# Eight slots of a fused convolution and gated MLP, taken in twos on TensorE

## The edit

The down products that stood after each of the slots 0 to 7 are put after every second one: two up blocks follow each other, and then come the halves of both. Slot 8 takes three halves and slot 9 one; slots 10 and 11 are as before. Where the row tiles exchange banks inside such a block (slots listed in `AHEAD`), half 0 of the newer slot is put ahead of half 1 of the older. The signals `bank_left` and the waits on it follow that order, with a wait for `down_done` beside the second one. The number and the shapes of the matmuls stay the same. At the end of the last group the order is changed in the same way.

```diff
--- before.py
+++ after.py
@@ -70,9 +70,25 @@
 
 
 
-RUNS_IN_SLOT = [(((-4, 1), (-3, 0)), ((-3, 1), (-2, 0))), (((-2, 1), (-1, 0)), ((-1, 1),)), (), (((0, 0),),)] + [
-    (((k, 1), (k + 1, 0)),) for k in range(8)]
-LAST_RUNS = (((8, 1), (9, 0)), ((9, 1), (10, 0)), ((10, 1), (11, 0)), ((11, 1),))
+
+
+RUNS_IN_SLOT = [
+    (),
+    (((-3, 0), (-4, 1)), ((-3, 1), (-2, 0)), ((-1, 0), (-2, 1)), ((-1, 1),)),
+    (),
+    (((0, 0),),),
+    (),
+    (((1, 0), (0, 1)), ((1, 1), (2, 0))),
+    (),
+    (((3, 0), (2, 1)), ((3, 1), (4, 0))),
+    (((5, 0), (4, 1)), ((5, 1),)),
+    (((6, 0),),),
+    (((6, 1), (7, 0)),),
+    (((7, 1), (8, 0)),),
+]
+LAST_RUNS = (((9, 0), (8, 1)), ((9, 1), (10, 0)), ((11, 0), (10, 1)), ((11, 1),))
+
+AHEAD = (1, 3, 5, 9, 11)
 OUT_SLOT = 1
 RING = 4
 
@@ -446,16 +462,20 @@
 
                 p = (i + 2 * half + 2 * (j % 2)) % GT
                 part, width = (hid_lo[j % RING], D) if low else (hid_hi[j % RING], 2 * D)
-                if enters and half == 1:
-                    pe.wait_ge(bank_left, GT * slot(n, j) + 2 * (i + 1))
+                turned = j if half == 1 else j - 1
+                if enters and (half == 0) == (turned + 1 in AHEAD) and turned >= 0:
+                    pe.wait_ge(bank_left, GT * slot(n, turned) + 2 * (i + 1))
+                    if turned in AHEAD and i == 1:
+                        pe.wait_ge(down_done, slot(n, turned))
                 for rows, t in ((LOWER, p), (UPPER, (p + 2) % GT)):
                     last = nc.tensor.matmul(down_ps[:, t, 0:width], part[rows, t * P:(t + 1) * P],
                                             down_w[rows, j, 0:width], start=enters and (j, half) == (0, 0),
                                             stop=leaves and (j, half) == (MT - 1, 1))
-                    if leaves and half == 0:
-                        last.then_inc(bank_left, 1)
-                if leaves and half == 1 and i == 1:
-                    last.then_inc(down_done, 1)
+                    closes = leaves and half == 1 and i == 1
+                    if closes and rows == UPPER:
+                        last.then_inc(down_done, 1)
+                    elif leaves and (half == 0) != (j + half in AHEAD):
+                        last.then_inc(bank_left, 2 if closes else 1)
 
             def down(run):
```

## What the kernel has to compute

```python
w = softmax(weight_gen, axis=-1)                   # (4, 4096, 8 heads, 7 taps)
x = einsum('bshk,bskhg->bshg', w, x_unfolded)      # 7 rows back in time, 24 channels a head
x = x.reshape(16384, 192)
g = x @ w_gate                                     # (192, 1536)
silu = g * (1.0 / (1.0 + np.exp(-g)))
val = x @ w_val
out = silu * val @ w_out                           # (1536, 192)
```

## Where the time went without the edit

| what | value |
|---|---|
| time, median of 3 runs (lowest to highest) | 1304.2 us (1304.16 to 1304.49) |
| the profiled execution's own time | 1303.31 us |
| its span | 1301.5 us |
| TensorE matmuls busy | 1271.7 us, 98% of the span |
| VectorE busy | 974.5 us, 75% |
| ScalarE busy | 644.2 us, 49% |
| share of TensorE in the chain that ended last | 93% |
| granted TensorE clock, mean | 0.997 of full speed |

### One profiled run, no edit

How to read it: one execution, slowest core, us unless ns; L and a number is a source line. 1 busy time by engine, 2 the same in 40 slices (tenths; PEclk the granted TensorE clock), 3 DMA queues, 4 the chain that set the end, 5 groups by cost and what they waited for, 6 DMA issues and landing times.

```text
span 1301.5 us, 33485 instructions
## 1 busy us (share of the span) xinstructions
PE 1271.7 (98%) x13467; PEld 1115.1 (86%) x13467; DVE 974.5 (75%) x1398; ACT 644.2 (49%) x1136; POOL 18.6 (1%) x29
## 2 busy tenths in 40 slices
PE   5899999999999999999999999999999999999998
PEld 3788888888888888898889988888888888888887
DVE  6978777777777786877878777787788777777743
ACT  6455546445555446454455454554455454544552
POOL 3200000000000000000000000000000000000000
PEclk8999999999999999999999999999999999999999
DMA  9110001110101110011101011101011100110000
GB/s 307 37 44 21 37 32 44 44 44 15 44 32 44 44 45 14 32 44 44 44 14 44 32 45 44 44 14 43 33 44 44 41 17 32 44 44 13 14 14 13
DMA packets 13162, 53.46 MB, mean 41 GB/s; under 512 B 1488, under 2 KB 4560, under 8 KB 12880
## 3 DMA queue, kind: packets, MB, share of 16 engines
q1 hardware_dynamic: 13008, 51.25, 11.1%
HBM read 38.66 MB, written 12.58 MB: 39 GB/s over the span
## 4 chain that ended last, share of the span: by engine, by line
PE 93%; DVE 1%; issue 1%; ACT 0%; DVEq 0%
PE ps L404 56%; PE ps L452 32%; PE ps L405 4%; DVE hid L725 1%; PE ps L375 1%; ACT silu L575 0%; DVE stat L704 0%; DVE out_sb L689 0%; ACT out_half L565 0%; DVE hid_lo L682 0%; DVE attn_main L662 0%; DVE stat L708 0%; DVE attn_tail L663 0%; DVE stat L706 0%; DVEq L724 0%
## 5 line engine op out<-in xcount | busy, mean ns | idle before, releaser
L575 ACT ACTIVATE silu<-ps 128x512 f32<-128x512 f32 x384 | 230.0, 599 | 607.1 <-PE ps L404 607.0
L725 DVE TENSOR_TENSOR hid<-ps,silu 128x512 f32<-128x512 f32 x384 | 264.7, 689 | 299.0 <-PE ps L405 220.2
L452 PE MATMUL ps<-down_w,hid_hi 64*128 64x384 f32 x3072 | 469.2, 356 | 0.0
L452 PE MATMUL ps<-down_w,hid_lo 64*128 64x192 f32 x3072 | 395.5, 252 | 0.0
L452 PEld LDWEIGHTS ps<-down_w,hid_lo 64*128 64x128 f32 x3072 | 295.3, 187 | 15.6
L452 PEld LDWEIGHTS ps<-down_w,hid_hi 64*128 64x128 f32 x3072 | 291.5, 184 | 11.8
L682 DVE TENSOR_TENSOR hid_lo<-hid,hid_hi 128x512 fp32r<-128x512 f32 x384 | 262.5, 684 | 0.1
L558 ACT CAST hid_hi<-hid 128x512 fp32r<-128x512 f32 x384 | 234.9, 612 | 4.2 <-DVE hid L725 4.2
L651 DVE TENSOR_TENSOR prod<-slab,probs 128x768 f32<-128x768 f32 x192 | 184.7, 963 | 4.5 <-POOL slab L342 0.4
L404 PE MATMUL ps<-xt_hi,up_hi 64*128 64x512 f32 x384 | 155.6, 405 | 9.7 <-DVE hid L725 8.5
L405 PE MATMUL ps<-xt_hi,up_hi 64*128 64x512 f32 x384 | 155.7, 405 | 0.0
(11 more groups left out here) (82 smaller groups left out, 2671.8 us busy)
## 6 DMA issues: line engine op xcount, KB each, us to landing
slab<-in_x SPq DMA_DIRECT2D x30, 960.0 KB
out<-out_sb SPq DMA_DIRECT2D x32, 384.0 KB, 2.3
probs<-in_weight_gen SPq DMA_DIRECT2D x1, 3136.0 KB, 10.8
slab<-in_x SPq DMA_DIRECT2D x2, 840.0 KB
up_raw<-in_moe_w_gate SPq DMA_DIRECT2D x12, 96.0 KB, 5.9
up_raw<-in_moe_w_val SPq DMA_DIRECT2D x12, 96.0 KB, 5.8
down_raw<-in_moe_w_out SPq DMA_DIRECT2D x1, 1152.0 KB, 8.0
probs<-in_weight_gen SPq DMA_DIRECT2D x1, 448.0 KB, 4.0
```

What stands on the lines that cost most here:

```text
L452: last = nc.tensor.matmul(down_ps[:, t, 0:width], part[rows, t * P:(t + 1) * P], down_w[rows, j, 0:width], start=enters and (j, half) == ( ...
L575: nc.scalar.activation(silu[j % 2][:], gate_ps[bank(par, j)], ACT.Silu).then_inc(silu_done, 1)
L725: nc.vector.tensor_tensor(hid[j % RING][:], value_ps[bank(par, j)], silu[j % 2][:], ALU.mult).then_inc(hid_done, 1)
```

## A guess before measuring

TensorE was taken to bound the kernel: 1304.2 + 8.9 (turns) - 2.8 (switches) - 2.5 (waits for hid) = 1307.8 us. The forecast was 1307.5 us, 1300 to 1314 in 8 of 10 cases.

## Timing with the edit

The edit cost 1.2% of the run time.

The changed kernel takes 1319.34 us (median of 5 runs, 1318.75 to 1319.89) where the kernel before takes 1304.2 us: a ratio of 1.0119, with a 95% interval of 1.0108 to 1.013. It is 15.1 us slower. The span of the profiled execution went from 1301.5 to 1318.1 us.

The account below looks back on a forecast made before the run.

Parts of the forecast that it names:

- the four added bank exchanges inside blocks: Row tiles exchanging banks with no up block between: six a group instead of two, about 0.07 us each, +8.9 us over 31 groups.
- the order of the two parts: At a turn, the entering pass follows the leaving one at the same distance, so the order was not seen to shorten the wait.
- TensorE's waits for hid: 8.5 us in all, many at the up block after slot 8; 2.5 us of this counted as gone.
- The gain after slot 8: Three down parts there instead of two let VectorE finish sooner than the next up block needs it; 2.5 us of waits gone.
- switches: Up block after a down block 2.07 us, after another up block 2.04; three more pairs a group save at most 2.8 us.

## Review

### Why the prediction was wrong

The forecast was 1307.5 us, slower, for the four added bank exchanges inside blocks; the kernel took 1319.34 us. The kernel did get slower, but by 15.1 us where 3.3 us were forecast.

**Main cause: a wait of its own ahead of the weight load.** The forecast took 0.07 us for each turn, that is for each exchange of banks with no up block between, as the kernel before showed, and said that the order of the two parts changes nothing about the wait. The order in fact costs nothing. But at the five turns of reversed order the diff adds a second wait, for `down_done`, which tells that the upper row tile has left. In the trace the weight load waits for `bank_left` itself, and the wait for `down_done` is a separate instruction of 51 ns ahead of it. The signal is not late: with either semaphore the last one comes 0.41 us after the start of the leaving matmuls. But the load follows the signal by 0.10 us where the separate wait has to end first, and by 0.04 us where the load waits itself. So it starts 0.51 us after the start of the leaving matmuls in place of 0.45 us. The second pass (a lo and a hi pair of matmuls) is then late like the first, and the turn costs a further 0.07 us.

With the upper tile counting up `bank_left` and a second, always met wait left in place, the kernel took 1308.24 us (a ratio of 1.0037 to before, against 1.0119): 11.1 us less, at the same number of instructions. A quiet group (the median distance between the first up matmuls of neighbouring groups) went from 39.59 to 39.22 us, and 0.37 us x 31 groups is 11.5 us. Swapping the two waits in the program (1320.55 us) or letting the lower tile count by 1 (1318.92 us) brought nothing back; in both the wait for `down_done` stays on an instruction ahead of the load. The failed step is "I see nothing in the order of the two parts that shortens the wait, since the entering pass follows the leaving one at the same distance": it looked at the order of the passes and left out the second wait that stands in the diff, and so priced at 0.07 us a turn that costs about 0.14.

At a turn the load for the next lo matmul starts 0.17 us after the start of the hi matmul before it (609.12 to 609.29 in the changed kernel), and 0.02 us after it where no wait holds it (606.19 to 606.21 in the kernel that signals by `bank_left` alone), so a wait that is still unmet costs although the matmul before is running. The Trainium skill, "TensorE: Matmul & The Clock Gate", section "Step-by-step: what each phase is for", says that TensorE can pull a weight load ahead of matmuls in flight. The trace agrees where no wait holds the load.

**Second cause: TensorE's waits for hid grew, where a gain was forecast.** The forecast read the 8.5 us of waits as standing, for a good part, at the up block after slot 8, and took 2.5 us as gone. Of the 15 waits only one, of 0.33 us, stood there. 3.1 us were in the first group, 2.6 us at the head of TensorE's loop, and 2.5 us at the up block of slot 5 in the seven groups in which ScalarE does a softmax exponential with two table loads in slot 2. The down block after slot 4, of 1.14 us, had covered the rest of that last wait, and the change moved that block away: the seven waits grew from 0.36 to 1.47 us each. An exponential group was 0.78 us over a quiet one before (39.97 less 39.19) and is 1.76 us over now (41.35 less 39.59): 7 groups x 0.98 us = 6.9 us lost. With the exponential one slot later the changed kernel took 1310.39 us, and these waits were gone.

The gain after slot 8 did come, though the 8.5 us do not hold it. Before, the weight load at the head of slot 9 began 0.04 us after the signal of hid, so it did wait for it, and the wait shows as a stretched block: a median of 2.18 us, now 2.05, about 3.9 us over 31 groups. Its row did not show this gain, so finding it was luck in part.

**Turns and switches.** The forecast priced four more turns a group at 8.9 us (4 x 0.07 x 31 is 8.7) and the pairs of up blocks at a gain of at most 2.8 us. With the separate late wait gone, both hold. Lo and hi starts of one pass that lie 0.13 us or more apart rise from 97 to 224, and these 127 are the added turns (one in slot 1 of 31 groups, and three in slots 5, 7 and 8 of 32). The down blocks then take 0.25 us a group more than before. The up blocks of slots 0 to 7 together take 16.42 us in place of 16.51 (sums of medians), 2.7 us over 31 groups; in the changed kernel it was 16.47, for behind a late pass the up block was slower (2.08 us in place of 2.05 in slot 2). With the gain at slot 9 as well, a quiet group takes 39.22 us against 39.19: the turns' cost and the gains nearly cancel.

Together, against the kernel before: quiet groups 0.40 x 31 = 12.4 us, exponential groups 6.9 us, and 3.2 us saved where the loop before lost 0.8 us in four groups; 16.1 of the 16.6 us between the two spans. That the kernel without the separate late wait took 1308.24 us, close to the forecast, is luck in part: it holds 7 us of exponential waits that the forecast did not have, and the 3.2 us saved at the loop.

What stays open is whether two signals can be waited for at no cost: no run had the wait for `down_done` on the load and the one for `bank_left` ahead of it.

### What to carry to other kernels

When a reordering makes an engine wait inside a dense stretch, read every wait that the diff adds, find on which instruction it stands, and measure from the signal to the weight load: here a pass behind a separate wait that was met last lost 0.07 us, 160 times (5 turns x 32 groups), and the same instruction cost nothing where it was met early. Before moving a block of work of the bounding engine, look for a periodic stall of another engine (an exponential with two table loads here) that this block covers, in the rare groups as well as in the common one. And compare quiet groups by the distance of starts, because a stretched pass counts as busy: here even a wait for hid did not show among the waits.

### What the runs showed that was not expected

The kernel before loses some 0.8 us at every sixth group, where TensorE's loop goes back to its head; this is the first up matmul after one such place:

```profile
306.03 0.49 PE L404 MATMUL ps<-xt_hi,up_hi 64*128 64x512 f32 x1 [0.66 <-DVE hid L725]
```

The trace names hid as its releaser here, and none for some of the same gaps in other kernels; the loss stands at the loop's head in all of them. It is there in the kernels with 33479 to 33505 instructions, four times 0.2 to 1.2 us, and absent in the four with 33649 or 33655, whose loop is longer by the separate waits. The kernel with the always met wait was thus faster than the one without it: 1308.24 us (a ratio of 1.0037 to before) against 1311.85 us (1.0058). That the length of the loop decides is not shown, and why it would was not tried.
